# Three small products of TensorE in another order: scores, second product, transposes

### Which function is being tuned?

```python
# chunked attention: 4 batches, 8 heads, 768 tokens, head size 64, 8 memory tokens
for c in range(nc):                                   # chunks of 32 queries, windows of 64 keys
    scores = scale * np.matmul(q_c, k_full.transpose(0, 1, 3, 2))
    scores = scores - np.max(scores, axis=-1, keepdims=True)
    a = np.exp(scores)
    a = a / (np.sum(a, axis=-1, keepdims=True) + 1e-09)
    out[:, :, c_start:c_end] = np.matmul(a, v_full)
...
x = attn_out as 3072 x 512
h = x @ w_in                                          # 512 -> 1024
solu = h * softmax(h)
ln = (solu - mu) / np.sqrt(var + 1e-06) * g_ln
x = ln @ w_out                                        # 1024 -> 512
h = x @ w_in2                                         # 512 -> 2048
return np.maximum(0.01 * h, h) @ w_out2               # 2048 -> 512
```

### What does the change do?

In the middle blocks TensorE takes the scores of unit a+2 first, then the second product of unit a, then the transposes of unit a+1; the inner products follow as before. The last such place of START changes too, and the scores that stood at the head of a block move to the end of the block before it. The steps of the other engines keep their order among themselves, except that stores of the layer's result (`store_ln`), which the list places behind a `scores` step, come ahead of the load of values in the queue.

```diff
--- before.py
+++ after.py
@@ -188,34 +188,31 @@
         ("hidden", 2, 0), ("shift", 8), ("probs", 7), ("x_hi", 5), ("norm", 0),
         ("hidden", 2, 1), ("stats_a", 1), ("x_lo", 5), ("solu", 1), ("spread", 6),
         ("hidden", 2, 2), ("expo", 8), ("tr", 0), ("square", 1),
-        ("probs_t", 7),
-        ("values", 6), ("load_v", 10), ("rsum", 8), ("probs", 8),
+        ("scores", 9), ("values", 6), ("probs_t", 7),
+        ("load_v", 10), ("rsum", 8), ("probs", 8),
 )
 BLOCK_STEPS = (
-        ("scores", 5), ("load_qk", 9), ("stats", -2),
+        ("load_qk", 9), ("stats", -2),
         ("hidden", -1, 3), ("x_hi", 2), ("shift", 5), ("spread", 3), ("x_lo", 2),
         ("hidden", 0, 0), ("expo", 5), ("neg_max", -1), ("norm", -2),
         ("hidden", 0, 1), ("rsum", 5), ("expo1", -1), ("tr", -2), ("probs", 5),
-        ("probs_t", 4),
-        ("values", 3), ("load_v", 7), ("x_hi", 3), ("solu", -1),
-        ("scores", 6), ("load_qk", 10), ("stats_a", -1), ("spread", 4),
+        ("scores", 6), ("values", 3), ("probs_t", 4),
+        ("load_v", 7), ("x_hi", 3), ("solu", -1), ("load_qk", 10), ("stats_a", -1), ("spread", 4),
         ("hidden", 0, 2), ("x_lo", 3), ("square", -1), ("shift", 6),
         ("hidden", 1, 0), ("stats", -1), ("w1_lo", 2), ("expo", 6),
         ("hidden", 0, 3), ("rsum", 6), ("norm", -1),
-        ("probs_t", 5),
-        ("values", 4), ("load_v", 8), ("neg_max", 0), ("probs", 6), ("x_hi", 4),
-        ("scores", 7), ("load_qk", 11), ("tr", -1), ("spread", 5),
+        ("scores", 7), ("values", 4), ("probs_t", 5),
+        ("load_v", 8), ("neg_max", 0), ("probs", 6), ("x_hi", 4), ("load_qk", 11), ("tr", -1), ("spread", 5),
         ("hidden", 1, 1), ("expo1", 0), ("x_lo", 4), ("shift", 7),
         ("hidden", 1, 2), ("stats_a", 0), ("solu", 0), ("expo", 7),
         ("hidden", 1, 3), ("rsum", 7), ("square", 0),
-        ("probs_t", 6),
-        ("values", 5), ("load_v", 9), ("neg_max", 1), ("probs", 7), ("x_hi", 5),
-        ("scores", 8), ("load_qk", 12), ("spread", 6), ("stats", 0), ("x_lo", 5),
+        ("scores", 8), ("values", 5), ("probs_t", 6),
+        ("load_v", 9), ("neg_max", 1), ("probs", 7), ("x_hi", 5), ("load_qk", 12), ("spread", 6), ("stats", 0), ("x_lo", 5),
         ("hidden", 2, 0), ("shift", 8), ("expo1", 1),
         ("hidden", 2, 1), ("expo", 8), ("solu", 1), ("stats_a", 1), ("norm", 0),
         ("hidden", 2, 2), ("rsum", 8), ("square", 1),
-        ("probs_t", 7),
-        ("values", 6), ("load_v", 10), ("tr", 0), ("probs", 8), ("w1_hi", 3),
+        ("scores", 9), ("values", 6), ("probs_t", 7),
+        ("load_v", 10), ("tr", 0), ("probs", 8), ("w1_hi", 3),
 )
 TAIL = (
         ("hidden", 20, 3), ("x_hi", 30), ("stats", 19), ("spread", 31), ("x_lo", 30),
```

### What did one profiled run look like?

One profiled execution on the slowest core, in us unless ns is written; L12 is line 12 of the kernel. 1 busy time (PEld: TensorE's weight loads), 2 busy tenths in 40 slices (PEclk: granted clock), 3 DMA queues, 4 the chain that ended last, 5 costly groups with the idle time before them and its releaser, 6 DMA issues.

```text
span 787.1 us, 15523 instructions
## 1 busy us (share of the span) xinstructions
PE 779.9 (99%) x6110; PEld 639.0 (81%) x6110; DVE 587.4 (75%) x934; ACT 471.4 (60%) x741; POOL 65.3 (8%) x156
## 2 busy tenths in 40 slices
PE   8999999999999999999999999999999999999998
PEld 5788888888888888888888888888878888888886
DVE  7988989987897897647653336656699698779775
ACT  4768887778864546455664456556645555445543
POOL 1233233322210000000000000000000000000000
PEclk9999999999999999999999999999999999999999
DMA  8846876775859588377754686546913730562002
GB/s 306 305 159 186 253 207 216 212 201 167 258 152 311 177 347 268 119 242 242 258 202 167 214 282 226 188 161 201 401 67 122 259 128 27 176 239 95 27 1 80
DMA packets 80663, 154.42 MB, mean 196 GB/s; under 512 B 6480, under 2 KB 31184, under 8 KB 80592
## 3 DMA queue, kind: packets, MB, share of 16 engines
q1 hardware_dynamic: 80592, 153.45, 58.4%
HBM read 96.80 MB, written 56.62 MB: 195 GB/s over the span
## 4 chain that ended last, share of the span: by engine, by line
PE 94%; DVE 3%; DMA 1%; issue 1%; ACT 0%; SPq 0%; DVEq 0%; ACTq 0%
PE hid_a L831 24%; PE scores_ps L831 22%; PE hid_b L831 21%; PE attn_ps L831 14%; PE probs_ps L831 7%; PE attn_ps L824 3%; PE scores_ps L796 3%; DMA g_scratch<-g_out 1%; PE probs_ps L808 1%; DVE ring_lo L1354 1%; DVE g_blk L1574 0%; PE hid_b L991 0%; DVE g_blk L1579 0%; DVE unit_max L1372 0%; DVE shifted L1375 0%
## 5 line engine op out<-in xcount | busy, mean ns | idle before, releaser
L1007 ACT ACTIVATE ring_hi<-g_blk 128x512 fp32r<-128x512 f32 x168 | 105.8, 632 | 107.4 <-PE hid_b L831 40.1
L1354 DVE TENSOR_TENSOR ring_lo<-g_blk,ring_hi 128x512 fp32r<-128x512 f32 x168 | 115.8, 690 | 38.0 <-ACT ring_hi L1007 34.8
L1215 ACT ACTIVATE g_out<-g_out 128x512 f32<-128x512 f32 x72 | 45.4, 630 | 69.0 <-DVE g_out L1558 37.1
L831 PE MATMUL scores_ps<-x_op_P_hi,w_hi 128*128 128x512 f32 x144 | 56.1, 390 | 0.0
L831 PE MATMUL scores_ps<-x_op_P_lo,w_hi 128*128 128x512 f32 x144 | 56.0, 389 | 0.0
L831 PE MATMUL scores_ps<-x_op_P_hi,w_lo 128*128 128x512 f32 x144 | 56.0, 389 | 0.0
L831 PE MATMUL hid_b<-ring_hi,w_hi 128*128 128x512 f32 x128 | 50.0, 391 | 0.2 <-DVE ring_lo L1354 0.2
L831 PE MATMUL hid_b<-ring_lo,w_hi 128*128 128x512 f32 x128 | 49.8, 389 | 0.0
L831 PE MATMUL hid_b<-ring_hi,w_lo 128*128 128x512 f32 x128 | 49.8, 389 | 0.0
L1007 ACT ACTIVATE wide_hi<-ln_blk 128x1024 fp32r<-128x1024 f32 x30 | 31.6, 1060 | 20.2 <-PE scores_ps L831 6.9
L1007 ACT ACTIVATE w_hi<-w_raw 128x1792 fp32r<-128x1792 f32 (+2 forms) x24 | 28.8, 1201 | 21.2 <-DVE w_raw L1513 8.1
(11 more groups left out here) (235 smaller groups left out, 2078.9 us busy)
## 6 DMA issues: line engine op xcount, KB each, us to landing
g_scratch<-g_out SPq DMA_DIRECT2D x96, 256.0 KB, 2.8
g_blk<-g_scratch SPq DMA_DIRECT2D x48, 512.0 KB, 7.2
attn_buf<-qk_in SPq DMA_DIRECT2D x32, 440.0 KB, 5.9
attn_buf<-v_in SPq DMA_DIRECT2D x32, 384.0 KB, 3.7
ln_scratch<-lnT SPq DMA_DIRECT2D x24, 512.0 KB, 6.3
ln_blk<-ln_scratch SPq DMA_DIRECT2D x24, 512.0 KB, 7.0
w_raw<-w_in SPq DMA_DIRECT2D x16, 512.0 KB, 4.3
t_raw<-x_scratch SPq DMA_DIRECT2D x24, 256.0 KB, 4.2
```

Source lines behind the costliest of these rows:

```text
L831: mm = pe.matmul(psum, weights[i], data[j], start=first and n == 0, stop=last and n == 2, skip_group_check=goes_on)
L1007: return act.activation(dst, src, ACT.Copy)
L1215: act.activation(x, x, ACT.Prelu, alpha=0.01).then_inc(s_g[q], 1)
L1354: return ve.tensor_tensor(dst, x, hi.bitcast(f32), ALU.subtract)
```

### What were the times without the change?

| what | value |
|---|---|
| median of 3 runs | 790.86 us (790.58 to 791.45) |
| profiled execution, its own time | 788.91 us |
| span of its records | 787.1 us |
| TensorE busy | 779.9 us (99%) |
| VectorE busy | 587.4 us (75%) |
| ScalarE busy | 471.4 us (60%) |
| GpSimd busy | 65.3 us (8%) |
| TensorE busy from 100 to 140 us, a stretch of the middle blocks | 40.00 of 40.00 us |
| granted clock of TensorE from 100 to 140 us | 1.00 of full speed |

### What did the forecast say?

The prediction took TensorE to bound the kernel; with 23 x about 0.00 us from the new order and no new wait likely, it forecast 790.5 us, between 788.8 and 791.8 us.

### What happened to the run time?

Slower: a run takes 0.89% more time than it did.

The changed kernel took 797.41 us (median of 6 runs, 796.13 to 798.74) against 790.72 us of the kernel before (789.86 to 792.77) beside it: a ratio of 1.0089, 95% interval 1.0076 to 1.0102. The change made the kernel slower by about 7 us. The profiled execution took 798.3 us, its span is 796.5 us.

A forecast was written before the change was run, and what follows sets the result against it.

The forecast's parts named there:

- TensorE bounds the middle blocks: Middle blocks: TensorE busy for 99% of the span, even rhythm of 6.10 us per unit, no idle time before any product.
- A new wait is unlikely: Scores in middle blocks: VectorE's subtraction ends at 159.20 us, the new order asks for it about 2.3 us later.
- The strongest way to a slower end: Copies behind the second product start 0.4 us later; TensorE waits 0.1 us in each of 25 places, giving 793.4 us.
- The gain of the order itself: Three small products reordered in the middle blocks: 2.44 us in both orders, so 23 x about 0.00 us.
- The stretch taken as a measure from the start of the kernel: One stretch already in the new order: 2.48 us, corrected to 2.44 us for a second product of 0.92 against 0.88 us.
- moved, not saved: Switches between kinds of product in the middle blocks only change place; their sum is 23 x about 0.00 us.

### Why was the prediction wrong?

The main cause of the measured outcome is one store. The change moved the `scores` steps forward in the list that orders all engines; a rule in the list's builder counts steps and hangs the stores of the normalised tiles on `scores`. The fourth store of the first group of four tiles thereby went out at 102.71 us instead of 91.27 us. VectorE's transpose into the same buffer waited 7.44 us for it, TensorE's scores waited 5.75 us for VectorE, and TensorE then ran at a mean clock of 0.56 for 6 us. With that one store put back, and all else of the change kept, the kernel took 788.72 us beside 789.96 us of the kernel before, where the changed kernel had taken 797.41 beside 790.72 us: by these ratios the one store costs 1.06%, 8.4 us, and the rest of the change gains about 1.3 us.

Point by point:

- That TensorE bounds the middle blocks was right: it was busy all the time from 60 to 180 us before, and every idle microsecond of the changed kernel there lies on the way to the end. TensorE's own account is 5.75 us of idle time and 2.6 us of lost clock at the first late store, 1.01 us of idle time at a second one, together 9.4 us, less some 1.2 us of shorter periods: 8.2 us. Counted from start to start it comes out the same: the two rounds with the waits took 14.25 and 7.38 us where the others took 6.05 us, together 9.5 us more. The last of VectorE's transposes starts at 237.2 us instead of 229.3 us, 7.9 us later. The profiled execution as a whole was 9.4 us longer (span 796.5 instead of 787.1 us); the last 1.5 us arise behind the part that was changed and stay unexplained. The medians are 6.7 us apart, since the profiled execution of the kernel before was faster than its median, and that of the changed kernel slower.
- "A new wait is unlikely" is the step that failed. The prediction looked at what TensorE's products need for themselves: it read from one undisturbed period that VectorE's subtraction ends 2.3 us before the scores would ask for it. The very wait that it had ruled out came, once, and took 5.75 us, since VectorE was itself held up by a store. The prediction had no term for the stores, though the description of the change already said that they move in the queue. Nobody asked who waits for a store: a transpose on VectorE, in whose queue the subtraction stands.
- The strongest way to a slower end was named as copies that start 0.4 us later in every unit and make TensorE wait, 793.4 us. The second product does start later, 0.97 us instead of 0.65 us behind the last inner product, but no wait followed: with the new order and the stores in their old places TensorE was busy for 40.00 of 40.00 us in both stretches from 100 to 180 us, and the kernel took 788.9 us. The outcome lay on the slower side by another mechanism.
- The gain of the order itself, put at 0.00 us a unit, was too small. The stretch taken as a measure from the start of the kernel (2.48 us, corrected to 2.44 us) holds a longer second product, for which it was corrected, and also a slower step from scores to second product than the middle blocks (0.68 instead of 0.65 us); there the new order takes 2.39 us. Over 23 units that is about 1.2 us, and the new order with the stores in their old places gained 0.18%, 1.4 us. The forecast that the switches are "moved, not saved" was mis-sized by that much.
- The late stores cost more in the new order than in the old. With the old order and the stores moved the ratio was 1.0074; the new order with the stores moved against the new order without is 1.0089 / 0.9982 = 1.0107. In the old order TensorE still has the transposes to do while VectorE is held up, and then needs only the split, not the subtraction behind it: it idled 3.11 us instead of 5.75 us. About 1.6 us of the difference are these two; the rest is that the late transpose started sooner against TensorE's products.

The second late store, the fourth of the second group, shows that a wait on VectorE costs TensorE only what exceeds the room behind it. In the changed kernel VectorE's transpose waited 2.58 us for it, and TensorE's next dependent product started 1.18 us late; with the one store of the first group put back the wait was 1.81 us and the product 0.11 us late. In both cases VectorE needed 7.3 us from the transpose to that product; TensorE was ready for it after 6.10 us in the one and after 7.18 us in the other.

### What carries over to other kernels?

Where one list orders all engines, moving a step of one engine also moves whatever is placed relative to it: compare the order of every queue before and after, the one that issues loads and stores above all, and not only that of the engine that was meant. For each operation that moves ask who reuses its buffer; a store that leaves late holds up the next writer, and with it all that stands behind that writer in its engine's queue. A store should be placed by the data it needs and the writer that waits for it, not by a count of unrelated steps.

### What did the runs show of the hardware that was not expected?

The same three kinds of small product cost 2.44 us in one order and 2.39 us in the other. In the old order the transposes follow inner products at once (0.23 us from start to start) but the second product starts 0.42 us after them; in the new order the transposes hand over to the inner products after 0.30 us, and the scores pay 0.32 us behind the inner products. The Trainium skill, "TensorEngine Tiling (Array Packing)", section "Key Properties", says that a change of the tiling mode drains TensorE. Both orders have three such changes in a round (128 x 128, 128 x 32 and 64 x 32 tiles), so a price by their number alone gives no difference; the measured 0.05 us come from which kinds follow each other, and no row shows whether a drain is their cause.

An idle time of 5.75 us was followed by about 6 us at a mean clock of 0.56, with inner products 0.43 us apart instead of 0.23 us; after the 1.01 us of idle time the mean clock of the stretch was 1.00. With the old order and only the stores moved, 3.11 us of idle time were followed by 6.2 us at a mean clock of 0.53.
